# One over the row sums goes over the partitions through DRAM, and x is scaled two pairs later

**Trace summary.** One profiled execution on the slowest core, in us unless ns is written; L12 is line 12 of the kernel. 1 busy time (PEld: TensorE's weight loads), 2 busy tenths in 40 slices (PEclk: granted clock), 3 DMA queues, 4 the chain that ended last, 5 costly groups with the idle time before them and its releaser, 6 DMA issues.

```text
span 2032.8 us, 33080 instructions
## 1 busy us (share of the span) xinstructions
PE 2013.4 (99%) x11030; PEld 1799.4 (89%) x11030; DVE 993.8 (49%) x2054; ACT 690.7 (34%) x1657; POOL 677.6 (33%) x642
## 2 busy tenths in 40 slices
PE   8999999999999999999999999999999999999999
PEld 6778889899899898998998998999989888898998
DVE  6763554553343443433434433434434357766666
ACT  7752122122221221221222222212212354655655
POOL 4456414141422223141424222231414687423210
PEclk9999999999999999999999999999999999999999
DMA  5586654553644644644635545545446578644644
GB/s 161 160 295 258 256 236 160 208 230 153 242 189 179 235 194 172 237 173 193 246 147 231 208 173 223 208 159 237 189 178 258 199 300 305 257 175 192 235 156 155
DMA packets 99147, 424.99 MB, mean 209 GB/s; under 512 B 28432, under 2 KB 28432, under 8 KB 93968
## 3 DMA queue, kind: packets, MB, share of 16 engines
q1 hardware_dynamic: 99088, 424.20, 54.4%
HBM read 386.42 MB, written 37.75 MB: 209 GB/s over the span
## 4 chain that ended last, share of the span: by engine, by line
PE 96%; DVE 2%; issue 1%; ACT 1%; DMA 0%; DVEq 0%; SPq 0%; ACTq 0%
PE bank L636 33%; PE bank L653 31%; PE mix_bank L653 16%; PE mix_bank L636 9%; PE bank L548 2%; PE mix_bank L586 2%; PE bank L569 1%; PE bank L599 1%; DVE h_lo L1179 1%; PE bank L670 0%; PE mix_bank L599 0%; DVE probs L955 0%; DVE h_turn L1165 0%; DVE sums L972 0%; DVE h_gate L1172 0%
## 5 line engine op out<-in xcount | busy, mean ns | idle before, releaser
L636 PE MATMUL bank<-ring,w 128*128 128x384 f32 x3960 | 723.0, 336 | 4.8 <-issue 2.6
L636 PEld LDWEIGHTS bank<-ring,w 128*128 128x128 f32 x3960 | 692.1, 188 | 11.9 <-issue 3.7
L653 PE MATMUL bank<-w,h_hi 128*128 128x512 f32 x1920 | 593.0, 390 | 0.8 <-DVE h_lo L1179 0.8
L813 ACT ACTIVATE h_turn<-bank 128x384 f32<-128x384 f32 x360 | 176.4, 490 | 1025.0 <-PE bank L636 1023.5
L653 PEld LDWEIGHTS bank<-w,h_hi 128*128 128x128 f32 x1920 | 359.4, 188 | 73.3 <-DVE h_lo L1179 1.2
L653 PE MATMUL bank<-w,h_lo 128*128 128x512 f32 x960 | 375.1, 391 | 0.0
L653 PE MATMUL mix_bank<-w,h_hi 128*128 128x512 f32 x960 | 297.2, 391 | 2.9 <-DVE h_lo L1179 2.9
L430 POOL CAST w<-raw 128x512 fp32r<-128x512 f32 x80 | 51.8, 647 | 619.2 <-PE bank L636 619.2
L1085 DVE SCALAR_TENSOR_TENSOR h_lo<-bank,h_hi 128x384 fp32r<-128x384 f32 x288 | 159.5, 554 | 155.5 <-ACT h_hi L818 151.0
L636 PE MATMUL mix_bank<-ring,w 128*128 128x384 f32 x1080 | 216.7, 335 | 0.0
L1108 DVE SCALAR_TENSOR_TENSOR y<-bank,route,y 128x512 f32 x168 | 120.3, 751 | 197.2 <-PE bank L653 195.7
(11 more groups left out here) (111 smaller groups left out, 1757.4 us busy)
## 6 DMA issues: line engine op xcount, KB each, us to landing
ring<-operands SPq DMA_DIRECT2D x420, 768.0 KB, 8.1
operands<-staged SPq DMA_DIRECT2D x42, 768.0 KB, 4.4
raw<-in_wA SPq DMA_DIRECT2D x20, 1024.0 KB, 10.4
raw<-in_wB SPq DMA_DIRECT2D x20, 1024.0 KB, 6.4
k_raw<-in_kT SPq DMA_DIRECT2D x16, 288.0 KB, 2.9
q_raw<-in_qT SPq DMA_DIRECT2D x16, 288.0 KB, 3.3
out<-y SPq DMA_DIRECT2D x18, 256.0 KB, 2.8
vv<-in_v SPq DMA_DIRECT2D x32, 128.0 KB, 2.8
```

Of the source, the lines that this page charges most:

```text
L636: last = nc.tensor.matmul(bank[4 * f + PRODUCT_BANK[i]][:, 0:TOK], w1[:, i, w, c, fs], ring[:, i, x, c, :], start=(c == 0 and s == 0 and i ...
L653: last = nc.tensor.matmul(bank[Y_BANK[SUB * j + n]][:, :], h[:, j, f, ns], w2[:, w, f, :], start=(f == order[0] and s == 0), stop=(f == or ...
L813: nc.scalar.activation(h_turn[:, j, f, :], bank[src][:, 0:TOK], ACT.Copy, scale=scale).then_inc(kept, 1)
```

**Starting point.**

| | before |
|---|---|
| time, median of 3 | 2035.11 us |
| the profiled execution: time | 2034.59 us |
| its span | 2032.8 us |
| PE busy (matmuls) | 2013.4 us, 99% |
| DVE busy | 993.8 us, 49% |
| ACT busy | 690.7 us, 34% |
| POOL busy | 677.6 us, 33% |
| share of PE in the chain that ended last | 96% |
| granted clock of PE, mean | 0.999 |

**Computes.**

```python
# q, k, v: (4, 8, 576, 64)
scores = np.where(mask, scale * q @ k.T + bias, -1e9)     # mask: 0 <= rel < 128
attn = np.exp(scores - scores.max(-1))
attn = attn / (attn.sum(-1) + 1e-9)
x = attn @ v                                              # -> (2304, 512)
P = np.exp(x @ w_gate - max)                              # then 8 Sinkhorn iterations
x = sum(P[:, e] * (np.maximum(x @ w1[e], 0) @ w2[e]) for e in range(8))
h = x @ w_in                                              # 512 -> 2048
out = (h * np.cos(h)) @ w_out
```

**Modification.** The ten columns of reciprocals of a pair (two heads, five query tiles) are transposed once, to ten rows of 128. DVE copies these to `den_turned`, SP stores them to a DRAM tensor and loads them back with a broadcast, one transfer for each head's 64 partitions, into one of two `den_rows`. `mixes` is copied unscaled to `xT` (`x_raw`), for which the next pair's product with v waits, and `xT` is scaled in place later, pair m-2 in stage 3 of pair m (`x_out`). `PIECES` is thinned out, three ring slots are loaded ahead of the last scores' wait, the last pair's turn moves behind the first up product, and the gate logits move from behind the fifth product to behind the seventh.

```diff
@@ -125,7 +125,6 @@
         y, y_at, y_size = place("y", [PART, ROWS, DM], F32)
         h_hi, hh_at, h_size = place("h_hi", [PART, 2, FC, TOK], F32R)
         h_lo, hl_at, _ = place("h_lo", [PART, 2, FC, TOK], F32R)
-        den_rows = place("den_rows", [PART, S], F32)[0]
         ident, ident_at, _ = place("ident", [PART, PART], F32)
         route = place("route", [PART, ROWS, E], F32)[0]
         neg_max = place("neg_max", [PART, 4, 2], F32)[0]
@@ -165,8 +164,11 @@
         x_last = share("x_last", [PART, KC, PAIR], F32)
         share = region(hh_at, hl_at)
         probs = share("probs", [PART, 4, 2, 2 * PART], F32)
+        den_rows = [share("den_rows0", [PART, S], F32)]
+        den_turned = share("den_turned", [2 * QT_N, 2, PART], F32)
         share = region(hl_at, hl_at + h_size)
         probsT = share("probsT", [PART, 4, 4 * PART], F32)
+        den_rows += [share("den_rows1", [PART, S], F32)]
         xT = [x2[0], x2[1], x_last]
         wg_raw = place("wg_raw", [PART, KC, E], F32)[0]
         wg_pad = place("wg_pad", [PART, KC, LANES], F32)[0]
@@ -179,6 +181,8 @@
 
         scratch = [nc.dram_tensor(f"operands{i}", (PAIR_TILES, PRODUCTS, PART, 4 * TOK), F32, kind="Internal").ap()
                    for i in range(2)]
+
+        den = nc.dram_tensor("den", (BLOCKS, 2, QT_N, PART), F32, kind="Internal").ap()
 
         def sem(name):
             return ctx.enter_context(nc.semaphore(name))
@@ -191,7 +195,7 @@
         scored, biased, exped = sem("scored"), sem("biased"), sem("exped")
         turned, turn_act, turn_dve = sem("turned"), sem("turn_act"), sem("turn_dve")
         mixed, den_ok, rden_ok = sem("mixed"), sem("den_ok"), sem("rden_ok")
-        den_spread, den_out, x_out = sem("den_spread"), sem("den_out"), sem("x_out")
+        den_mm, den_out, den_stored, den_in, x_raw, x_out = sem("den_mm"), sem("den_out"), sem("den_stored"), [sem("den_in0"), sem("den_in1")], sem("x_raw"), sem("x_out")
 
         wg_in, wg_ok, lg_mm, lg_out, lg_T, lg_sb = (sem("wg_in"), sem("wg_ok"), sem("lg_mm"), sem("lg_out"), sem("lg_T"),
                                                     sem("lg_sb"))
@@ -241,8 +245,7 @@
             return sum(slot[4] for slot in pt_slots(g))
 
 
-        PIECES = {10: ((0, 0), (0, 1)), 11: ((0, 2),), 12: ((0, 3),), 13: ((0, 4), (0, 5)), 14: ((0, 6), (1, 0), (1, 1)),
-                  15: ((1, 2),)}
+        PIECES = {10: ((0, 0),), 11: ((0, 1), (0, 2)), 12: ((0, 3),), 13: ((0, 4), (0, 5)), 14: ((0, 6),), 15: ((1, 0),)}
 
         block = ctx.enter_context(nc.Block())
 
@@ -300,6 +303,18 @@
                     sp.dma_start(vv[0:S % PART, buf, QT_N - 1, h, :],
                                  v[m, whole:S, h * D:(h + 1) * D]).then_inc(v_in[buf], 16)
 
+            def move_den(m):
+
+                sp.wait_ge(den_out, m + 1)
+                sp.dma_start(den[m, :, :, :].rearrange("h t p -> (h t) p"), den_turned[:, m % 2, :]).then_inc(den_stored, 16)
+                sp.wait_ge(den_stored, 16 * (m + 1))
+                if m >= 2:
+                    sp.wait_ge(x_out, m - 1)
+                for h in range(2):
+                    sp.dma_start(den_rows[m % 2][h * D:(h + 1) * D, :],
+                                 den[m, h, :, :].rearrange("t p -> (t p)")[0:S].unsqueeze(0).to_broadcast([D, S])
+                                 ).then_inc(den_in[m % 2], 16)
+
             load_pair(0)
             load_v(0)
             sp.dma_start(wg_raw[:, :, :].rearrange("p c e -> p (c e)"), wg[:, :]).then_inc(wg_in, 16)
@@ -308,18 +323,24 @@
             for m in range(1, BLOCKS):
                 if m + 1 < BLOCKS:
                     load_pair(m + 1)
+                if m >= 2:
+                    move_den(m - 2)
                 load_v(m)
                 if m == 5:
                     load_w2(0)
                 for n, q in PIECES.get(m, ()):
                     store_operand(n, q)
             load_w1(1)
+            move_den(BLOCKS - 2)
 
             sp.wait_ge(bias_ok, 1)
+            for i in (P1, P2, P6):
+                load_slot(0, 0, i, built=0)
             sp.wait_ge(scored, 3 * BLOCKS)
-            for i in (P1, P2, P6, P3, P5):
+            for i in (P3, P5):
                 load_slot(0, 0, i, built=0)
-            for q in range(3, 5):
+            move_den(BLOCKS - 1)
+            for q in range(1, 5):
                 store_operand(1, q)
             sp.wait_ge(biased, ALL)
             load_slot(0, 0, P7, built=0)
@@ -496,7 +517,7 @@
             for m in range(8, BLOCKS):
                 for n, q in PIECES.get(m, ()):
                     make_operand(n, q)
-            for q in range(3, PRODUCTS):
+            for q in range(1, PRODUCTS):
                 make_operand(1, q)
 
             for q in range(3):
@@ -576,7 +597,7 @@
                 if part == 0:
                     pe.wait_ge(v_in[m % 2], (m // 2 + 1) * 64)
                     if m:
-                        pe.wait_ge(x_out, m)
+                        pe.wait_ge(x_raw, m)
                 pe.wait_ge(*copied(2 * k))
                 pe.wait_ge(*copied(2 * k + 1))
                 for slot in range(len(pt_slots(2 * part))):
@@ -589,16 +610,12 @@
                                                 start=(i == 0), stop=(i == len(blocks(t)) - 1))
                 last.then_inc(mixed, 2)
 
-            def spread_den(m):
+            def turn_den(m):
 
                 pe.wait_ge(rden_ok, m + 1)
                 pe.wait_ge(*copied(min(NG * (m + 1), ALL - 2)))
-                for t, (q0, nq, _, _) in enumerate(QT):
-                    to = den_bank(m)[:, q0:q0 + nq] if t < QT_N - 1 else mixes[:, S:S + nq]
-                    for h in range(2):
-                        last = nc.tensor.matmul(to[h * D:(h + 1) * D, :], rden[0:nq, m % 2, h, t:t + 1].to_broadcast([nq, D]),
-                                                ident[0:nq, 0:nq], start=True, stop=True)
-                last.then_inc(den_spread, 1)
+                nc.tensor.transpose(den_bank(m)[0:2 * QT_N, 0:PART], rden[:, m % 2, :, :].rearrange("p h t -> p (h t)"),
+                                    ident[:, :]).then_inc(den_mm, 1)
 
             def stage(n):
 
@@ -611,7 +628,7 @@
                 if g == 0 and m:
                     mix(3 * m - 1)
                 if g == 1 and m:
-                    spread_den(m - 1)
+                    turn_den(m - 1)
                 if g in (3, 5):
                     mix(3 * m + (g - 3) // 2)
 
@@ -717,22 +734,24 @@
                     for i in range(GROUP_ROWS):
                         rows = 2 * LANES + E
                         at = (t * GROUP_ROWS + i) * rows
-                        last = nc.tensor.transpose(bank[3][:, at:at + rows], logits[0:rows, t, i, :], ident[0:rows, 0:rows])
+                        last = nc.tensor.transpose(bank[7][:, at:at + rows], logits[0:rows, t, i, :], ident[0:rows, 0:rows])
                 last.then_inc(lg_T, 1)
 
             product(0, 0, 0)
+            turn_den(BLOCKS - 1)
             product(0, 0, 1)
             mix(ALL // 2 - 1)
-            spread_den(BLOCKS - 1)
             product(0, 0, 2)
             product(0, 0, 3)
-            product(0, 0, 4)
-            gate_logits()
-            for n in range(5, PER_TILE):
-                if SEQUENCE[n] == (P7, 0):
+            for n in range(4, PER_TILE):
+                if SEQUENCE[n] == (P7, 1):
                     pe.wait_ge(lg_sb, GROUP_ROWS)
+                if SEQUENCE[n] == (P1, 1):
+                    pe.wait_ge(den_out, BLOCKS)
                 product(0, 0, n)
-                if SEQUENCE[n] == (P6, 1):
+                if SEQUENCE[n] == (P2, 1):
+                    gate_logits()
+                if SEQUENCE[n] == (P3, 1):
                     turn_logits()
             down_rows(0, 0)
             period(0, 1)
@@ -832,7 +851,7 @@
                 nc.scalar.activation(logits[:, 2, :, :], bank[7][0:3 * LANES, 0:2 * PART].rearrange("p (i n) -> p i n", i=2),
                                      ACT.Copy).then_inc(lg_out, 1)
 
-            def relu_period(p, turned=None, turning=None, after_second=None):
+            def relu_period(p, turned=None, turning=None, after_third=None):
 
                 keep(p, 0)
                 if turned is not None:
@@ -843,11 +862,11 @@
                 relu(p, 0)
                 keep(p, 2)
                 relu(p, 1)
-                if after_second is not None:
-                    after_second()
                 if turned is not None:
                     x2_row(turned + 2, bank[3])
                 keep(p, 3)
+                if after_third is not None:
+                    after_third()
                 keep(p, 4)
                 relu(p, 2)
                 keep(p, 5)
@@ -860,7 +879,7 @@
                     for n in range(SUB):
                         x2_row(turning + n, bank[0] if n != 1 else bank[4])
 
-            relu_period(0, after_second=logits_out)
+            relu_period(0, after_third=logits_out)
             relu_period(1)
```

(48 more changed lines are left out.)

**After the run.** Change in run time: +1.3%.

The changed kernel took 2062.6 us (median of 4, 2057.44 to 2064.26) against 2034.85 us (median of 4, the three runs above and the profiled one): the ratio is 1.0132, 95% interval 1.012 to 1.0145. It is slower by about 28 us; 2027.5 us was forecast.

What follows compares the result with a forecast made beforehand. PE was taken to set the attention's pace. From 2035.1 us, 12 us won over 15 pairs and 4.5 us given back at the handover made 2027.6 us; predicted 2027.5 us, range 2020 to 2035 us.

Steps and rivals of the forecast that it cites:

- PE sets the attention's pace: Attention, 40 to 60 us: PE is busy all 20.00 us, DVE 14.42 and ACT 16.06.
- twenty products less: Attention: a pair could lose 1.0 us of 8.45; 0.8 us taken for each of 15 pairs, 12 us in all.
- the strongest way to no gain: SP queue waits for every pair's store; v, P7 and third operand come late, taking back 12 us and more, for 2036 us.
- give back 4.5 us in all: Handover after the attention: P7 some 3 us late and 1.5 us more from later operands, 4.5 us back.
- the load of ring slot P7 3 us late: Handover: P7 and P4 are loaded only behind four stores of the second operand, so P7 comes some 3 us late.
- later operands 1.5 us: Handover: six pieces of the second operand instead of four are still unbuilt at the end; later operands cost 1.5 us more.
- the earlier slots as a help: Handover: three ring slots are loaded earlier, which helps where PE before waited 1.83 us for a ring load; no separate size.

**Why the prediction was wrong.**

The main cause of the measured 28 us is the round trip of the reciprocals through DRAM on the SP queue, which issues in the order of its program and also carries k, q, v, the operand stores and the ring loads; in the changed kernel it stood 52.4 us in 15 turns for the landing of its own store. With the store and the loads back left out and all else as changed, the kernel took 2028.5 us, 34 us less than the changed kernel's 2062.6 and 5.7 us less than the kernel before. So the products saved were worth something, and the transfers cost six times that. (In that run x isn't divided by the row sums, and 2.8 us of the profiled gain of 6.5 arise only in the MLP, from a cause that is open.)

Point by point:

- The forecast said that PE sets the attention's pace, and that twenty products less would be worth 0.8 us a pair, 12 us in all. That part was right: without the transfers the attention ended at 128.5 us against 139.9, which is 11.4 us.
- **The step that failed is that the queue's wait for each landing was left out of the sum** and told only as the strongest way to no gain, "12 us and more back, for 2036 us". In the attention alone it took back 22.4 us (the end went from 128.5 to 150.9 us), and the transfers took 34 us in the whole kernel. Before, one pair took 8.45 us, and the queue issued k, q and v for it in one go, from 82.38 to 85.51 us for one, without a landing to wait for. In the changed kernel the landing took 2.4 us at the shortest and 6.6 us behind k, q and a 1 MB load. As an estimate from these rows, 3.13 us of issues, 1.10 us for the loads back and a landing of 2.4 to 6.6 us fill 6.7 to 10.8 us of the pair's 8.45, operand stores not counted. So v, last in line, came near its deadline and past it in nine waits: PE stood 16.4 us for v. Loading v ahead of the move took those waits away and gave 9 us (2053.5 us).
- In the attention the forecast had one deadline in mind, v's; the runs show three. With v first, DVE stood 14.0 us for the rows loaded back (`den_rows`). With the loads back issued a turn later, so that the queue hardly ever had a landing to wait for, DVE stood 31.5 us in twelve waits and the kernel took 2073.7 us. With v first and x scaled two stages later, DVE's wait was 2.2 us, but k and q came late (PE stood 5.2 us for them), and the attention still ended 11.3 us later than without transfers. The kernel before with nothing but a 400-byte store and its landing added in that place lost 6.7 us, so standing in the queue is enough to cost time, without traffic. The traffic isn't cleared by that: with v first and the late scaling, k, q and v took a median of 3.7, 4.1 and 3.5 us to land between 10 and 125 us, against 2.9, 3.5 and 2.9 us without the transfers. How the 11.3 us that remained divide between the standing queue and the traffic of the loads back wasn't tried, and is open.
- The handover was forecast to give back 4.5 us in all: the load of ring slot P7 3 us late, later operands 1.5 us. It gave back 18.9 us: 6.9 before the first up product, since the five ring loads stood behind pair 14's store for 6.0 us and were issued at 154.61 us, 3.7 us behind the attention's end (the forecast had counted the earlier slots as a help); 6.8 us in the first period, where PE stood 6.19 us for P7, behind four operand stores; and 5.2 us in the third, whose operand was late. Part of this isn't the transfers': without them the first period was 4.9 us longer than before, and of 11.4 us won in the attention only 3.8 were left at the fourth period. These 7.6 us, from the later building and storing of the operands, are more than the 4.5 forecast by themselves.
- Setting the ring loads ahead doesn't mend it. In the kernel with v first and the late scaling, with the loads of slots P1, P2 and P6 ahead of pair 14's store and P7 and P4 ahead of the second operand's stores, the first down rows began 9.0 us earlier, but POOL's staging buffer came free 5.0 us later and the third period began 4.9 us later, and the kernel took 2059.8 us against 2052.0 without that edit.

The Trainium skill, in "DMA: Bandwidth & Descriptors", section "Anatomy of one DMA — SWDGE (gpsimd) path", puts the fixed cost of a transfer that GpSimd issues at about 2.0 us, most of it the receipt of the write, and a DRAM target heaviest. The stores here are issued by SP, and the traces went below that: with v first the 5 KB store landed within 1.85 us of its issue (34.99 to 36.84 us), and the 400-byte store added to the kernel before within 1.21 us (35.71 to 36.92 us). The measured times decide. The same page's section "Queues, rings and completion order" says that an engine's descriptors are taken in ring order and that a semaphore's increment lands behind all earlier writes of that DMA engine. The traces are in line with this: the same 5 KB took 6.6 us behind k, q and a 1 MB load and 9.6 us behind three ring loads of 768 KB.

**What to carry to other kernels.**

Moving a small result through DRAM took two landings here, one for which the queue stood and one for which DVE stood, and the wait in the queue was paid by whatever was issued behind it: before such a change, list what follows in that queue, each with its deadline, and add the landing as it is under the load of that stretch, not of an idle queue. When a change takes work off the engine that sets the pace, run it once with the new path's transfers left out: this gives the ceiling for that order of the rest (here 5.7 us, where 7.6 was forecast) before the path is tuned. Time won in one stage arrives at the next only if what feeds that stage is ready earlier too.

**What the runs showed of the hardware.**

The landing of a 5 KB store, by the time from its issue to the next issue of a queue that waits for it, ran from 1.85 us (34.99 to 36.84, with v loaded first; in the changed kernel 2.4 us, 89.05 to 91.48) through 6.0 us (147.47 to 153.42 in the changed kernel, behind an operand store and a 1 MB load) to 9.6 us (137.11 to 146.66, with the ring slots asked for first, behind three ring loads). The store is the same in all of them.

PE's long waits cost more than they last. In the changed kernel six up matmuls took 2.26 us right after a wait of 8.65 or 6.19 us, and 1.29 us at 178.39 us, behind other work. PE stood from 150.94 to 159.59 us; the granted clock was 1.00 from 150 to 154 us and 0.50, the lower of the two levels, 1.2 GHz, from 156 to 164 us, so also in the first 4.4 us in which PE worked again.
